# Attention: the transposed groups of q leave PSUM through VectorE, those of k and of the decays through ScalarE

## The edit

VectorE copies the six turned groups of q out of PSUM, at the end of its natural part (three, then three more one weaving step later). ScalarE keeps the six groups of the decays and the six of k, and passes over the two steps in which it took q. TensorE waits on VectorE where the bank it wants held a group of q, and before a unit it also waits for VectorE's last copy of q.

```diff
         def wait_turn_bank(*name):
 
             if turn_at[name] >= 2:
-                pe.wait_ge(A.sem, A.at(*TURNS[turn_at[name] - 2]))
+                before = TURNS[turn_at[name] - 2]
+                by = V if before[0] == "component" and GROUPS[before[2]][0] == "q" else A
+                pe.wait_ge(by.sem, by.at(*before))
...
             def unit(u):
                 kt, qt = KT[u % 2], QT[u % 2]
                 pe.wait_ge(A.sem, A.at("component", u, N_G - 1))
+                pe.wait_ge(V.sem, V.at("component", u, 11))
...
                 tt(KP[:, :, 1, :], nat(K[:, :]), nat(im), ALU.mult, "k_turned", u)
                 yield
+                for i in range(6):
+                    ve.wait_ge(T.sem, T.at("turned", u, "q", i))
+                    copy(four_steps(QT[u % 2], i), turn_bank("component", u, 6 + i)[0:HD2, :].rearrange("p (t n) -> p n t", t=4),
+                         "component", u, 6 + i)
+                    if i % 3 == 2:
+                        yield
...
                 for _ in range(4 + 1 + len(DIST) + 7):
                     yield
-                for name in ("q", "k"):
-                    for i in range(6):
-                        take_turned(u, name, i)
-                        if i % 3 == 2:
-                            yield
+                yield
+                yield
+                for i in range(6):
+                    take_turned(u, "k", i)
+                    if i % 3 == 2:
+                        yield
```

## The computation

```python
mag = np.sqrt(a_re * a_re + a_im * a_im)
scale = np.minimum(mag, 0.999) / (mag + 1e-06)
a_re_n, a_im_n = (a_re * scale, a_im * scale)
for t in range(S):                      # B, H, S, D = 4, 8, 768, 48
    ar, ai = (a_re_n[:, :, t, :, None], a_im_n[:, :, t, :, None])
    new_re = ar * S_re - ai * S_im
    new_im = ar * S_im + ai * S_re
    kv = np.einsum('bhd,bhe->bhde', k[:, :, t], v[:, :, t])
    S_re, S_im = (new_re + kv, new_im)
    y[:, :, t] = np.einsum('bhd,bhde->bhe', q[:, :, t], S_re)
```

## Baseline

| what | value |
|---|---|
| time, median of 3 runs | 2942.01 us (2941.88 to 2943.78) |
| the profiled execution: time / span | 2941.2 us / 2939.9 us |
| TensorE busy (matmul) | 2440.5 us, 83% |
| VectorE busy | 1619.4 us, 55% |
| ScalarE busy | 903.1 us, 31% |
| GpSimd busy | 257.3 us, 9% |
| VectorE, busy tenths in the first 12 of 40 slices | 797797788775 |
| ScalarE, the same | 323313322322 |
| TensorE, the same | 145545545556 |

### Profiler output for the unedited kernel

The page is one execution under the profiler, slowest core; times in us unless marked ns, Lnnn a source line. Parts: engine busy times, 40 slices in busy tenths (PEclk is TensorE's granted clock), DMA queues, the critical chain, the costliest instruction groups (busy, mean ns, idle before and its releaser), DMA issues.

```text
span 2939.9 us, 49938 instructions
## 1 busy us (share of the span) xinstructions
PE 2440.5 (83%) x22046; PEld 2161.6 (74%) x22046; DVE 1619.4 (55%) x2473; ACT 903.1 (31%) x1421; POOL 257.3 (9%) x199
## 2 busy tenths in 40 slices
PE   1455455455567999998999999999999999999999
PEld 1344344444465888866998999899999999999998
DVE  7977977887757988875333333333333333333333
ACT  3233133223227998871111111111111111111111
POOL 0000000000004666550000000000000000000000
PEclk8566566566568999999999999999999999999999
DMA  2021011011015000001000000000000000000001
GB/s 72 5 58 58 33 49 58 34 27 58 12 43 183 1 1 1 1 22 43 1 22 22 1 21 22 22 1 22 22 22 1 22 22 22 1 22 22 1 11 54
DMA packets 62279, 82.02 MB, mean 28 GB/s; under 512 B 27504, under 2 KB 44144, under 8 KB 62064
## 3 DMA queue, kind: packets, MB, share of 16 engines
q1 hardware_dynamic: 62064, 78.83, 8.4%
HBM read 64.67 MB, written 14.16 MB: 27 GB/s over the span
## 4 chain that ended last, share of the span: by engine, by line
PE 73%; DVE 18%; issue 4%; ACT 3%; DMA 1%; POOL 0%; SPq 0%; DVEq 0%; ACTq 0%; POOLq 0%
PE bank L781 22%; PE bank L783 22%; PE bank L782 22%; DVE KQ L417 6%; DVE W L417 5%; DVE entry L417 2%; PE bank L303 2%; PE bank L385 1%; DVE blk L546 1%; DVE QK L417 1%; PE bank L375 1%; ACT W L600 1%; PE bank L351 1%; PE bank L400 1%; ACT AT L603 1%
## 5 line engine op out<-in xcount | busy, mean ns | idle before, releaser
L1094 ACT ACTIVATE Hh<-bank 128x512 fp32r<-128x512 f32 x384 | 229.5, 598 | 1315.1 <-PE bank L783 1315.1
L1056 DVE SCALAR_TENSOR_TENSOR Hl<-bank,Hh 128x512 fp32r<-128x512 f32 x384 | 265.5, 691 | 520.3 <-ACT Hh L1094 520.0
L1062 DVE SCALAR_TENSOR_TENSOR acc<-bank,Pw,acc 128x384 f32<-128x384 f32 x384 | 237.4, 618 | 506.7 <-PE bank L783 506.7
L783 PE MATMUL bank<-W2h,Hl 128*128 128x384 f32 x1536 | 514.1, 335 | 0.0
L781 PE MATMUL bank<-W2h,Hh 128*128 128x384 f32 x1536 | 514.0, 335 | 0.0
L782 PE MATMUL bank<-W2l,Hh 128*128 128x384 f32 x1536 | 513.6, 334 | 0.0
L783 PE MATMUL bank<-x_rest,W1l 128*128 128x512 f32 x960 | 374.7, 390 | 0.0
L782 PE MATMUL bank<-x_rest,W1h 128*128 128x512 f32 x960 | 374.6, 390 | 0.0
L781 PE MATMUL bank<-x_rest,W1h 128*128 128x512 f32 x960 | 373.8, 389 | 0.0
L781 PEld LDWEIGHTS bank<-W2h,Hh 128*128 128x128 f32 x1536 | 288.4, 188 | 3.1
L782 PEld LDWEIGHTS bank<-W2l,Hh 128*128 128x128 f32 x1536 | 288.3, 188 | 3.1
(11 more groups left out here) (160 smaller groups left out, 3570.5 us busy)
## 6 DMA issues: line engine op xcount, KB each, us to landing
entry<-in_moe_w SPq DMA_DIRECT2D x32, 768.0 KB, 5.6
x_rest<-x_store SPq DMA_DIRECT2D x10, 768.0 KB, 8.4
entry<-in_a_re SPq DMA_DIRECT2D x8, 576.0 KB, 3.8
entry<-in_a_im SPq DMA_DIRECT2D x8, 576.0 KB, 4.9
entry<-in_q SPq DMA_DIRECT2D x8, 576.0 KB, 6.0
K<-in_k SPq DMA_DIRECT2D x8, 576.0 KB, 6.9
Vs<-in_v SPq DMA_DIRECT2D x8, 576.0 KB, 6.6
x_store<-yh SPq DMA_DIRECT2D x16, 288.0 KB, 3.5
```

Source lines behind the costliest of these rows:

```text
L783: return pe.matmul(out, al, bh, start=False, stop=last)
L1056: ve.scalar_tensor_tensor(out=Hl[hb][:, f, :], in0=bank[f][:, :], scalar=0.0, in1=Hh[hb][:, f, :].bitcast(F32), op0=ALU.max, op1=ALU.subtr ...
L1062: ve.scalar_tensor_tensor(out=row, in0=bank[4 + t][:, 0:D], scalar=Pw[:, n * PT + t, e:e + 1], in1=row, op0=ALU.mult, op1=ALU.add).then_in ...
L1094: ac.activation(Hh[hb][:, f, :], bank[f][:, :], ACT.Relu).then_inc(A.sem, A.tick("hidden_high", u, n, f))
```

## A guess before measuring

The attention was taken as mostly VectorE-bound, but at seams bound by ScalarE's copies ahead of q. Seven seams gain 21.0 us, unit 0 pays 3.3, so 17.7 us off: 2924 us, range 2915 to 2934.

## Measured

The edit saved 1.2% of the run time.

The kernel took 2908.05 us (median of 4 runs, 2907.28 to 2910.87) against 2941.95 us before (4 runs, 2940.75 to 2943.78). The ratio is 0.9884, with a 95% interval of 0.9873 to 0.9896: 33.9 us less. The prediction had 2924 us and a range of 2915 to 2934, so the direction was right and the gain was about twice the forecast.

A forecast was written before the change was run, and what follows sets the result against it.

The forecast's parts named there:

- The wait named in the chain: At the seam between units, ScalarE's four AT copies (261.28 to 264.56 us) hold up TensorE's third q group and chunk states.
- the gain per seam: At each of 7 seams: 3.1 us removed, 0.1 us given back, about 3.0 us gained, 21 us in all.
- The low end of the range: 2915 us: a larger gain at seams where TensorE runs at a lower clock.
- The cost in unit 0: Unit 0's natural part: q's copies behind two k multiplications (2 x 1.35 us), six copies 0.1 us slower each; 3.3 us, once.
- The price of a copy: A q group's copy out of a bank: an estimated 0.69 us on VectorE against ScalarE's 0.58.
- The strongest way to be slower: VectorE takes q late at every seam, state operations queue behind six copies (4.1 us); with unit 0 about 10 us, 2952 us.

## Afterwards

### Why the prediction was right in direction and wrong in size

**The main cause.** A seam here is the stretch between two units, from VectorE's first step of the totals of the decays to the first scaling for the next unit; there are 7. The change took a TensorE idle stretch of 2.7 to 2.9 us out of each. That wait cost its own length, and it also left TensorE at half its clock for the matmuls behind it. The gain of 33.9 us (2941.95 to 2908.05 us) has two parts. With the wait for ScalarE left in place and TensorE kept busy in it by 12 useless transposes, the kernel took 2923.56 us against 2944.97: 21.4 us, or 3.0 us per seam (27.88 to 24.85 us), came back through the clock alone. From there to the changed kernel the seams shrink from 24.85 to 22.55 us, 2.3 us each, 16 us in all: the chunk states start 2.6 us earlier, since the wait is gone, and 0.3 us is lost again behind that. Together that is 37.3 us at the seams. The rest of the kernel gives 3.4 us of it back on balance: 2.2 us in unit 0, 1.7 in the part behind the attention (which differs as much from trace to trace) and 0.5 elsewhere, against 1.0 gained in the bodies of the units.

**The wait named in the chain: right.** The prediction said that TensorE's third group of q, and the chunk states behind it, wait for four ScalarE copies into the tile `AT`, and that VectorE stands idle then and can take q in that time. After the change those copies are off the chain of waits, and the chunk states start 6.24 us into a seam instead of 9.07. The forecast had 3.0 us for this, the traces have 2.83.

**The term that was mis-sized: the gain per seam.** The prediction put 3.0 us per seam, 21 us in all, taking all of TensorE's work behind the wait at its old durations. The traces have 5.33 us per seam, 37.3 us in all. The 2.5 us that were left out are matmuls at a higher clock: before, the stretch from the third q group to the third chunk state (160.65 to 166.50 us in the first seam) ran at a granted clock of 0.50, that is 1.2 GHz, up to its last 0.15 us, and after the change the same work ran at 1.00, 2.4 GHz. The same 16 chunk-state matmuls took 2.4 to 2.7 us before, and after the change 1.48 us in five of the seven seams and 2.0 to 2.1 in the other two, where the full clock came 7.6 to 7.8 us after the seam's start. The low end of the range, 2915 us, was explained by a larger gain where TensorE runs at a lower clock, but no price was taken for it; the rows for it were there, since the chain of waits in the trace before had the first 16 chunk-state matmuls at 2.48 us and the next 16 at 1.80 us in one seam.

The Trainium skill, "TensorE: Matmul & The Clock Gate", section "Part 1: The HAM clock gate", says that TensorE's clock is set by how busy it has recently been, at either half or all of 2.4 GHz. The trace agrees: 0.50 and 1.00 are the levels it shows. The section "HAM oscillation — how this bites in real kernels" prices such a pause as the time at half clock times one half: for the 5.7 us behind the wait in the first seam that makes an estimate of 2.9 us. With the wait filled this seam got 2.3 us shorter (27.03 to 24.73 us), and the mean of the seven 3.0 us, so the estimate has the right size and is too high for this seam.

**The cost in unit 0: right in kind, 1.1 us too high.** It was put at 3.3 us. From the start of q's multiplications to the first scaling, the traces have 13.31 us before and 15.47 after, 2.2 us. The two multiplications for k were charged in full at 2.7 us, but before the change ScalarE didn't have its first q group at their start either: it took it 3.8 us after the start of q's multiplications, VectorE 5.1 us after it, only 1.3 us later. The price of a copy was right (686 ns against an estimate of 0.69 us, ScalarE 582 ns).

**The strongest way to be slower occurred only in small part, but its price is worth knowing.** The prediction feared that VectorE would take q late at each seam, behind its state operations, and held against it that these are small and far apart. The first three groups it takes almost in time (TensorE waits at most 0.23 us for the first). In front of the fourth it does three state operations, and TensorE waits 0.4 us for it in the second seam. With VectorE made to repeat three of its steps for the totals (3.3 us) in front of q's first group, the kernel took 2946.05 us against 2944.97 before. The chunk states started 3.2 us later and the seams grew by 5.7 us each, so a late VectorE costs nearly twice its delay.

**Most of the gain doesn't need VectorE.** With VectorE taking only the first three of the six q groups the kernel took 2913.02 us, a ratio of 0.9892 beside 0.9884 for six. With ScalarE taking all of them, and only its AT copies moved behind q groups, it took 2919.65 us: 25.3 us off 2944.97, without VectorE. There ScalarE is short of time further on (the first output matmul waits 0.89 us for the last AT copy), and part of the chunk states still ran at half clock. Its seams have a mean of 24.80 us against 22.55. Two seams in which the full clock came at nearly the same point (7.9 and 7.8 us after the seam's start) took 24.59 and 23.25 us, and TensorE's waits for copies in them differ by the same 1.3 us. So some 1.3 us per seam are what the second engine is worth; the other 0.9 us are left for the clock.

### What to carry to other kernels

When a wait on TensorE goes, price the matmuls behind it again: read the granted clock of the stretches before and behind the wait, and take the durations that the same instruction has at the full clock elsewhere in the trace. If TensorE has to wait and is at the lower clock behind it, filling the wait with matmuls that nobody reads tells in one run what the clock costs (here 21.4 us, beside the 33.9 us of the whole change), and it can be a gain by itself where the wait can't be removed. An engine that is mostly idle (ScalarE, 31% busy) can still hold the path: look at what stands ahead of the copy that frees a bank, and move it or give the copy to an engine that has nothing ahead of it.

### What the runs showed of the hardware

A pause of TensorE of 2.7 to 2.9 us was followed by work at half clock in all seven seams before, in two ways. In three seams the granted clock was 0.50 up to the pause and stayed there through it and through unbroken work behind it (5.7 us in the first seam). In the other four it had risen to 1.00 before the pause or at its start (5.0 to 5.7 us after the seam's start), fell back to 0.50 within 0.8 us of the pause's end, and stayed there for 6.8 to 10.2 us (6.8 in the second seam, 265.36 to 272.19 us). So the same instructions took 27.03 to 28.85 us before, and 22.18 to 23.25 after. What decides which of the two happens, no run here shows. With the waits filled, six of the seven seams took 24.73 to 24.79 us and one 25.31.

The filling was done at about half clock (0.55 over 2.60 us in the first seam), and the full clock was there when the awaited copy came, in all seven seams: useless work at the low clock, here transposes, still bought the high clock for the real work.
